# Q and K rearranged through DRAM, V as the stationary operand of the state products, Q and K made by VectorE alone

**Profiler page.** The page is one execution under the profiler, slowest core; times in us unless marked ns, Lnnn a source line. Parts: engine busy times, 40 slices in busy tenths (PEclk is TensorE's granted clock), DMA queues, the critical chain, the costliest instruction groups (busy, mean ns, idle before and its releaser), DMA issues.

```text
span 935.1 us, 13253 instructions
## 1 busy us (share of the span) xinstructions
PE 768.9 (82%) x4864; PEld 736.7 (79%) x4864; DVE 492.5 (53%) x895; ACT 366.3 (39%) x815; POOL 255.6 (27%) x241
## 2 busy tenths in 40 slices
PE   0008879788995888999996788999998587999998
PEld 0008759788995787999996676999998576999998
DVE  7955647576653444766644442856644542121544
ACT  5842526755321324754422132765332131131321
POOL 6144846463112125220113123330102220010100
PEclk9999989899999679999999598999999689999999
DMA  9314434536743542021353543003253543000062
GB/s 296 142 34 127 120 118 144 160 119 222 242 161 111 154 108 93 11 81 56 127 177 102 145 115 97 18 2 134 84 193 106 146 124 123 40 1 1 22 221 79
DMA packets 88433, 106.53 MB, mean 114 GB/s; under 512 B 14544, under 2 KB 81360, under 8 KB 88368
## 3 DMA queue, kind: packets, MB, share of 16 engines
q1 hardware_dynamic: 88368, 105.68, 36.0%
HBM read 72.55 MB, written 14.16 MB: 93 GB/s over the span
## 4 chain that ended last, share of the span: by engine, by line
PE 52%; SPq 21%; DVE 12%; issue 5%; ACT 4%; DMA 4%; POOL 1%; DVEq 0%; ACTq 0%; POOLq 0%
PE bank L1142 51%; SPq L303 18%; SPq L290 2%; DMA out<-out_sb 2%; DVE logr L871 2%; DMA stream<-in_w_tok 1%; DMA region<-qk 1%; DVE hT L1052 1%; SPq L296 1%; DVE phasor L908 1%; DVE logr L867 1%; PE bank L1291 1%; DVE phasor L917 1%; ACT hT L709 1%; DVE phasor L915 1%
## 5 line engine op out<-in xcount | busy, mean ns | idle before, releaser
L1142 PE MATMUL bank<-hT,w_sb 128*128 128x384 f32 x864 | 166.7, 339 | 8.4 <-DVE hT L1052 8.3
L1142 PE MATMUL bank<-uT,w_sb 128*128 128x384 f32 x864 | 170.4, 346 | 3.4 <-DVE uT L1046 3.4
L1142 PEld LDWEIGHTS bank<-hT,w_sb 128*128 128x128 f32 x864 | 151.6, 189 | 11.6 <-DVE hT L1052 11.6
L1142 PEld LDWEIGHTS bank<-uT,w_sb 128*128 128x128 f32 x864 | 156.7, 195 | 4.6 <-DVE uT L1046 3.4
L1142 PE MATMUL bank<-tok,z 128*128 128x384 f32 x864 | 157.7, 337 | 0.0
L1142 PEld LDWEIGHTS bank<-tok,z 128*128 128x128 f32 x864 | 149.5, 188 | 0.0
L1142 PE MATMUL bank<-region 96*128 96x128 f32 x384 | 66.3, 343 | 46.1 <-DMA region<-qk 32.3
L1142 PEld LDWEIGHTS bank<-region 96*128 96x128 f32 x384 | 60.9, 249 | 52.1 <-DMA region<-qk 35.5
L1052 DVE SCALAR_TENSOR_TENSOR hT<-bank,hT 128x384 fp32r<-128x384 f32 x96 | 52.9, 553 | 83.5 <-ACT hT L709 83.4
L551 POOL TENSOR_TENSOR stream<-stream,shrink 128x384 f32<-128x384 f32 x24 | 27.0, 1124 | 254.1 <-DMA stream<-in_k 190.0
L709 ACT ACTIVATE hT<-bank 128x384 fp32r<-128x384 f32 x96 | 46.1, 480 | 86.1 <-PE bank L1142 86.1
(11 more groups left out here) (122 smaller groups left out, 1289.6 us busy)
## 6 DMA issues: line engine op xcount, KB each, us to landing
tok<-w_tok_split SPq DMA_DIRECT2D x48, 768.0 KB, 4.4
region<-stream SPq DMA_DIRECT2D x144, 64.0 KB, 2.4
region<-qk SPq DMA_DIRECT2D x144, 64.0 KB, 2.4
w_tok_split<-tok_part SPq DMA_DIRECT2D x24, 384.0 KB, 3.0
stream<-in_q SPq DMA_DIRECT2D x24, 192.0 KB, 2.6
stream<-in_k SPq DMA_DIRECT2D x24, 192.0 KB, 2.7
w_raw<-in_w SPq DMA_DIRECT2D x12, 384.0 KB, 5.6
stream<-in_v SPq DMA_DIRECT2D x24, 192.0 KB, 3.3
```

The costliest lines, as they stand in the source:

```text
L1142: return t.matmul(o, lhsT, rhs, start=start, stop=stop, is_transpose=turned)
```

**Timings so far.**

| what | value |
|---|---|
| time, median of 2 runs | 937.27 us (931.34 to 943.19) |
| the profiled execution: its time, its span | 936.77 us, 935.1 us |
| busy: TensorE matmul (PE), VectorE (DVE), ScalarE (ACT), GpSimd (POOL) | 768.9, 492.5, 366.3, 255.6 us |
| granted TensorE clock, mean over the span | 0.932 |
| chain that ended last, by engine | PE 52%, SyncE's queue (SPq) 21%, DVE 12%, issue 5%, ACT 4%, DMA 4% |
| of that chain, the issues of line 303 (the DMAs of 64 KB across the partitions) | 17.9% |
| 300 to 360 us (attention of the second batch) | PE busy 49.60 us of 60, clock 0.75 |
| 510 to 575 us (end of the second batch, attention of the third) | PE busy 48.85 us of 65, clock 0.74 |
| 575 to 730 us (mixers of the third batch) | PE busy 141.94 us of 155, clock 0.98 |
| DMA packets, MB moved | 88433, 106.53 |

**Computes.**

```python
a_n = a * min(|a|, 0.999) / (|a| + 1e-6)          # complex, per head, token, feature
for t in range(S):
    state = a_n[t] * state + outer(k[t], v[t])    # complex 48 x 48 state per head
    y[t] = q[t] @ real(state)
u = x + (x.T @ U @ V).T;   x = u + relu(u @ w_ch1) @ w_ch2
theta = x @ w_theta
u = x + w_tok_r @ (x * cos(theta)) + w_tok_i @ (x * sin(theta))
out = u + relu(u @ w_ch)
```

**Patch.** Q and K sit side by side in DRAM and in SBUF, and VectorE makes both, in three operations of 768 columns per chunk; GpSimd makes none. Each of K and Q leaves SBUF in one transfer of 384 KB to a scratch tensor in DRAM and comes back in another with the 96 feature parts on the partitions; the same is done for the gains, which are made and sent earlier. In the state products V is stationary and K moves (96 columns instead of 48), two heads share a block of the bank, ScalarE copies the result to SBUF and TensorE turns it with four transposes. The state update waits for those and no longer by itself for the values. The six output tiles of a batch have storage of their own instead of two buffers in turn. The rank products move from bank 2 to bank 4.

```diff
+    q_sorted = nc.dram_tensor("q_sorted", [C, 2 * G * P, P], F32)
+    k_sorted = nc.dram_tensor("k_sorted", [C, 2 * G * P, P], F32)
+    gain_sorted = nc.dram_tensor("gain_sorted", [2 * G * P, C - 1], F32)
...
-        grow, shrink = sb("grow", [P, 2, D]), sb("shrink", [P, 2, D])
+        scale = sb("scale", [P, 2, 2, D])
         qk_at = nc.sbuf_base
         qk = sb("qk", [P, 6 * D])
-        Qz = [piece.rearrange("p (r m) -> p r m", r=2) for piece in (stream[:, 4 * D:6 * D], qk[:, 0:2 * D])]
-        Kz = [piece.rearrange("p (r m) -> p r m", r=2) for piece in (stream[:, 6 * D:8 * D], qk[:, 2 * D:4 * D])]
+        QKz = [piece.rearrange("p (j r m) -> p j r m", j=2, r=2) for piece in (stream[:, 4 * D:8 * D], qk[:, 0:4 * D])]
+        Qz, Kz = [[both[:, j, :, :] for both in QKz] for j in range(2)]
...
+        out_tile = [out_sb[:, 0, :], out_sb[:, 1, :], tA[:, :], tB[:, :], tC[:, :], tD[:, :]]
...
+        KV = stream[:, 11 * D + H * P:11 * D + H * P + PAIRS * 2 * HD].rearrange("p (j d) -> p j d", j=PAIRS)
...
-            def to_rows(rows, cols, landed):
-
-                for r in range(2):
-                    for i in range(G):
-                        at = r * HD + i * FINE
-                        sp.dma_start(rows[at:at + FINE, :, :], cols(r, i)).then_inc(landed.sem, 16)
-
-            def keys_across(b, c):
-                sp.wait_ge(s_K.sem, s_K.at(b, c + 1))
+            def sort_keys(b, c):
+
+                sp.wait_ge(s_Q.sem, s_Q.at(b, c + 1))
+                sp.dma_start(k_sorted[c].rearrange("(n p) t -> p n t", p=P),
+                             Kz[c % 2].rearrange("p r (i t) -> p (r i) t", i=G)).then_inc(s_k_out[c % 2].sem, 16)
+
+            def sort_queries(b, c):
+
+                sp.wait_ge(s_Q.sem, s_Q.at(b, c + 1))
+                sp.dma_start(q_sorted[c].rearrange("(n p) t -> p n t", p=P),
+                             Qz[c % 2].rearrange("p r (i t) -> p (r i) t", i=G)).then_inc(s_q_out[c % 2].sem, 16)
+
+            def keys_back(b, c):
+                sp.wait_ge(s_k_out[c % 2].sem, s_k_out[c % 2].at(b, c // 2 + 1))
                 if c >= 2:
                     sp.wait_ge(s_score.sem, s_score.at(b, 2 * c - 2))
                 elif b:
                     region_free(b, c)
-                to_rows(KT[c % 2], lambda r, i: Kz[c % 2][:, r, i * P:(i + 1) * P], s_kt_in[c % 2])
-
-            def queries_across(b, c):
-                sp.wait_ge(s_Q.sem, s_Q.at(b, c + 1))
+                sp.dma_start(KT[c % 2][0:2 * HD, :, :], k_sorted[c].rearrange("(n h) t -> n h t", h=H))\
+                    .then_inc(s_kt_in[c % 2].sem, 16)
+
+            def queries_back(b, c):
+                sp.wait_ge(s_q_out[c % 2].sem, s_q_out[c % 2].at(b, c // 2 + 1))
                 if c >= 2:
                     sp.wait_ge(s_yt.sem, s_yt.at(b, c - 1))
                 elif b:
                     region_free(b, c)
-                to_rows(QT[c % 2], lambda r, i: Qz[c % 2][:, r, i * P:(i + 1) * P], s_qt_in[c % 2])
+                sp.dma_start(QT[c % 2][0:2 * HD, :, :], q_sorted[c].rearrange("(n h) t -> n h t", h=H))\
+                    .then_inc(s_qt_in[c % 2].sem, 16)
 
             def region_free(b, c):
 
@@ -325,10 +343,16 @@
                 else:
                     sp.wait_ge(s_ch.sem, s_ch.at(b - 1, 2 * KD))
 
-            def gains_across(b):
-
-                sp.wait_ge(s_gain.sem, s_gain.at(b, 1))
-                to_rows(gain_rows, lambda r, i: gain[:, i, :], s_gain_in)
+            def sort_gains(b):
+
+                sp.wait_ge(s_gain.sem, s_gain.at(b, 2))
+                sp.dma_start(gain_sorted.rearrange("(n p) c -> p n c", p=P),
+                             gain[:, :, :, :].rearrange("p r i c -> p (r i) c")).then_inc(s_gain_out.sem, 16)
+                sp.wait_ge(s_gain_out.sem, s_gain_out.at(b, 1))
+                if b:
+                    sp.wait_ge(s_state.sem, s_state.at(b, 0))
+                sp.dma_start(gain_rows[0:2 * HD, :, :], gain_sorted.rearrange("(n h) c -> n h c", h=H))\
+                    .then_inc(s_gain_in.sem, 16)
...
-                        keys_across(b, c + 1)
+                        keys_back(b, c + 1)
+                        queries_back(b, c + 1)
                         if c + 2 < C:
                             load_v(b, c + 2)
-                        queries_across(b, c + 1)
+                    if c + 2 < C:
+                        sort_keys(b, c + 2)
+                        sort_queries(b, c + 2)
                 if not last:
                     sp.wait_ge(s_Q.sem, s_Q.at(b, C))
-                    sp.wait_ge(s_K.sem, s_K.at(b, C))
...
+                if not last:
+                    sort_gains(b_next)
...
+                    sort_keys(b_next, 0)
+                    sort_queries(b_next, 0)
                     load_qk(b_next, 1)
                     load_v(b_next, 2)
-                    keys_across(b_next, 0)
-                    queries_across(b_next, 0)
-                    gains_across(b_next)
+                    keys_back(b_next, 0)
+                    queries_back(b_next, 0)
                     load_qk(b_next, 2)
-                for n in range(2 * KD - 1):
+                for n in range(KD):
                     store(b, n)
                 if not last:
-                    keys_across(b_next, 1)
-                    queries_across(b_next, 1)
+                    sort_keys(b_next, 1)
+                    sort_queries(b_next, 1)
+                for n in range(KD, 2 * KD - 1):
+                    store(b, n)
+                if not last:
+                    keys_back(b_next, 1)
+                    queries_back(b_next, 1)
                 store(b, 2 * KD - 1)
...
-            def keys(b, c):
-                pool.wait_ge(s_qk_in[c % 2].sem, s_qk_in[c % 2].at(b, c // 2 + 1))
-                pool.wait_ge(s_exp.sem, s_exp.at(b, c + 1))
-                scaled = qk_in[c % 2][:, 1, :]
-                g.tensor_tensor(scaled, scaled, shrink[:, c % 2, :], ALU.mult).then_inc(s_kf.sem, 1)
-                pool.wait_ge(s_kf.sem, s_kf.at(b, c + 1))
-                pool.wait_ge(s_phasor.sem, s_phasor.at(b, c // G * G + G))
-                if c >= 2:
-                    pool.wait_ge(s_ktr.sem, s_ktr.at(b, 2 * c - 2))
-                    pool.wait_ge(s_score.sem, s_score.at(b, 2 * c - 3))
-                elif b and c == 1:
-                    pool.wait_ge(s_ch.sem, s_ch.at(b - 1, KD))
-                elif b:
-                    pool.wait_ge(s_mix.sem, s_mix.at(b - 1, 2 * C - 2))
-                for r in range(2):
-                    ins = g.tensor_tensor(tiles(Kz[c % 2][:, r, :]), tiles(scaled), phasor_of(c, r), ALU.mult)
-                ins.then_inc(s_K.sem, 1)
...
+                if c + 1 < C:
+                    act.wait_ge(s_kv.sem, s_kv.at(b, c + 1))
+                    if c >= 1:
+                        act.wait_ge(s_kv_t.sem, s_kv_t.at(b, c))
+                    a.activation(KV[0:112, :, :], bank[4][0:112, 0:D].rearrange("p (j d) -> p j d", j=PAIRS), ACT.Copy)\
+                        .then_inc(s_kv_sb.sem, 1)
...
-            def queries(b, c):
+            def queries_keys(b, c):
                 dve.wait_ge(s_qk_in[c % 2].sem, s_qk_in[c % 2].at(b, c // 2 + 1))
                 dve.wait_ge(s_exp.sem, s_exp.at(b, c + 1))
-                scaled = qk_in[c % 2][:, 0, :]
-                d.tensor_tensor(scaled, scaled, grow[:, c % 2, :], ALU.mult).then_inc(s_qf.sem, 1)
+                d.tensor_tensor(qk_in[c % 2], qk_in[c % 2], scale[:, c % 2, :, :], ALU.mult).then_inc(s_qf.sem, 1)
                 dve.wait_ge(s_qf.sem, s_qf.at(b, c + 1))
                 dve.wait_ge(s_phasor.sem, s_phasor.at(b, c // G * G + G))
                 if c >= 2:
                     dve.wait_ge(s_score.sem, s_score.at(b, 2 * c - 3))
+                    dve.wait_ge(s_ktr.sem, s_ktr.at(b, 2 * c - 2))
                 elif b and c == 1:
                     dve.wait_ge(s_ch.sem, s_ch.at(b - 1, KD))
                 elif b:
                     dve.wait_ge(s_mix.sem, s_mix.at(b - 1, 2 * C - 2))
                 for r in range(2):
-                    ins = d.tensor_tensor(tiles(Qz[c % 2][:, r, :]), tiles(scaled), phasor_of(c, r), ALU.mult)
+                    ins = d.tensor_tensor(QKz[c % 2][:, :, r, :].rearrange("p j (i t) -> p j i t", i=G),
+                                          qk_in[c % 2].rearrange("p j (i t) -> p j i t", i=G),
+                                          phasor_of(c, r).unsqueeze(1).broadcast_to([P, 2, G, P]), ALU.mult)
                 ins.then_inc(s_Q.sem, 1)
...
 
-                kv, now, total = heads(bank[4][0:2 * HD, 0:D], H), state[0:2 * HD, :, :], state_sum[0:2 * HD, :, :]
-                dve.wait_ge(s_kv.sem, s_kv.at(b, c + 1))
+                def pairs(ap):
+                    return ap.rearrange("p (j e) d -> p j e d", e=2)
+
+                now, total = state[0:2 * HD, :, :], state_sum[0:2 * HD, :, :]
+                kv = bank[2][0:2 * HD, :].rearrange("p (j e d) -> p j e d", e=2, d=64)[:, :, :, 0:HD]
```

(115 more changed lines are left out.)

50 lines of the change are left out of this document (21 added, 29 removed).

**Forecast.** SyncE's queue was taken to bound the attention stages, with a round-trip latency replacing it. 937 - 32 - 18 - 10 + 5 = 882, plus 5 us for sharing with weight loads: 887 us, between 862 and 917 in 8 cases of 10.

**Outcome.** New time over old: 0.9441, so faster.

| | before | after |
|---|---|---|
| time, median | 933.65 us (10 runs, 926.16 to 943.19) | 881.42 us (11 runs, 875.77 to 885.71) |
| ratio, 95% interval | | 0.9441, 0.9408 to 0.9474 |
| span of the profiled execution | 935.1 us | 881.5 us |
| PE, DVE, ACT, POOL busy | 768.9, 492.5, 366.3, 255.6 us | 742.9, 501.4, 375.7, 175.0 us |
| mean granted TensorE clock | 0.932 | 0.963 |

The kernel is 5.6% faster. SyncE's queue has all but left the chain (21 to 1%); the landing of DMAs, VectorE and more of TensorE stand there instead. Two more executions of the kernel after, which the median leaves out, took 869.59 and 880.38 us.

What follows compares the result with a forecast made beforehand.

Steps and rivals of the forecast that it cites:

- main step: Attention stages: SyncE's queue is the bound; twelve issues become four, some 2.5 us, and a round-trip latency takes its place.
- round trip: K and Q out to DRAM and back in the attention loop: put at 12 us, turning once in two chunks.
- 8 us a batch: Attention loop: about 9.3 us a chunk instead of 11, 1.7 us on five chunks, 32 us in all.
- The 11 us: Traced chunk of the third batch before the change: about 11 us read from one set of scores to the next.
- The step from chunk 0 to chunk 1: Before the three later attentions: some 6 of the 8.1 us waits for output tiles go, 18 us in all.
- sharing with the weight loads: First batch: 5 us added to the time because the transfers share with the weight loads.
- The term of 10 us: First batch, where line 303 fills the chain before the first scores: a gain of about 10 us more.
- The wider operations of VectorE fit into its idle time: VectorE: the copies and wider operations fit into its idle time; no time was added for them.
- The transposes: TensorE: twenty times four more transposes at 0.55 us, 11 us, half falling into waits, so 5 us added.

**Why the prediction was right.**

The prediction said 887 us (862 to 917), faster with 0.83; measured were 881.42 us. Its main step was that SyncE's queue bounds the attention stages with twelve issues a chunk, that four issues take it off the path, and that a round trip takes its place. That is what the runs show.

**The main cause: fewer DMA issues on SyncE's queue.** With the transfers through DRAM alone, on the kernel before, the time was 886.40 us, ratio 0.9452, where the whole change has 0.9441. With only the direct transfers put back into the changed kernel it was 912.34 us (0.9761). And with the trip through DRAM kept but each write cut into six, it was 921.49 us (0.9882), at equal bytes over the same path. With the direct transfers put back the queue has 21% of the chain that ended last, as before the change; after it, 1%. An issue of 64 KB takes the queue 0.60 us, twelve 7.5 us a chunk. Ahead of the second chunk of batch two, from 282.37 to 311.01 us, the kernel before works off thirty such transfers, five stores and a load of Q and K, and only 5.5 of these 28.6 us are waits, for output tiles. The Trainium skill, "DMA: Bandwidth & Descriptors", section "Issuing engines are not separate DMA queues", says that the sequencer's time to initiate a DMA is usually small relative to the DMA itself. Here one issue is 0.60 us beside a landing time of 2.4 us, a quarter of it, but twelve in a row outlast it three times, and these decided the time. The Trainium skill, "DMA: Bandwidth & Descriptors", section "Rules for kernel authors", says to coalesce many small transfers into one large one; these runs agree.

**The round trip was put at 12 us; it measured 9.1 us** from Q and K complete (509.26 us) to the next scores (518.33), and scores, masks and making took 5.5 us where 6.6 were assumed. The loop turned in 7.3 us a chunk there and in 7.9 in the mean of the later batches, not in 9.3. The forecast of 8 us a batch for five steps, 1.6 us each, was near all the same: the four steps after the first gave 6.6 us, since they had taken 9.6 us in the mean before and not 11. The 11 us were misread: the scores of the traced chunk begin at 547.82 us and those ahead of it at 538.24, 9.6 us apart; 11.9 us is the step before. Both terms were 1.4 us a chunk too high, and cancel: luck, not a right reading.

**The step from chunk 0 to chunk 1 was mis-sized: 18 us in all were forecast for it, 23 with its fifth of the loop's 8 us a batch; 35 came** (21.0 to 9.2 us, three times). The prediction read only the wait for output tiles there, 8.1 us before each later attention. The step held more: 3.80 us of six issues for the gains, 7.61 us of five stores of which 5.5 us are waits for the output tiles, and twice twelve issues. The transfers alone took it to 14.5 us, the output tiles alone to 15.8 us (919.87 us, ratio 0.9852), the change without its transfers (output tiles, gains sent earlier) to 11.0 us, the whole change to 9.2 us.

**The first batch gave 4.2 us up to the end of its mixing, where 13 were forecast** (8 of the loop, 10 more before the first scores, less 5 for sharing with the weight loads). The term of 10 us has the wrong sign: the first scores begin 7.4 us later than before (77.16 against 69.76 us). VectorE's last phase is ready at 57.6 us and not at 51.9, because GpSimd, free of the keys, splits weights beside VectorE's work on the phases; in every trace in which GpSimd makes K it is ready at 51.8 to 52.0 us, in every one in which VectorE does at 57.6 to 57.7. The five steps after the first scores took 41.9 us against 53.3, which is more than the 8 forecast; the mixer behind them took 2.5 us more.

**"The wider operations of VectorE fit into its idle time" was right for the loop and wrong for the whole.** With K given back to GpSimd and all else as changed, the kernel took 870.95 us, ratio 0.9305, whose interval (0.9253 to 0.9357) lies below that of the whole change (0.9408 to 0.9474). So this part of the change costs about 1.4%. 7.0 of the 9.5 us between the two profiles are there before the first scores.

**The transposes were put at 11 us of TensorE, half of it hidden in waits, so 5 us.** They take 12.0 us of TensorE. With K stationary again the kernel took 876.70 us, 0.938 of the kernel before by its four times (868 to 883 us) and 0.9298 by the two shorter ones, so the new state products cost some 5 to 13 us; the 5 us may stand. The products themselves gained nothing (20.6 us and 12.0 us of turning against 32.2 us).

**Not forecast: the mixers got 1.3 to 2.0 us longer each.** The gains are made earlier, in ScalarE's order ahead of the hidden rows; it then waits for them 17.7 us in three batches, and the hidden rows wait behind it: at 402.12 us TensorE stands 0.63 us for them, where the kernel before has no such wait. From the first product of batch two's mixer to the end of its mixing the kernel before takes 129.7 us and the one with the transfers alone 129.7 us, while four kernels with early gains (the whole change, the direct transfers put back, GpSimd's keys, K stationary) take 131.5 to 131.8 us. The two in which the granted clock had not fallen at the start of this mixer differ by as much: 128.2 us with the output tiles alone, 130.2 us with the writes cut in six. But the last batch, in which no gains are made, took 1.2 us more there too (128.8 to 130.0 us). So early gains explain at most a part, no run moved them alone, and the rest is open. They take 3.8 us of issues out of the first step.

**Clock was not in the sum.** Of the 53.6 us between the profiles 27.6 are less idle time of TensorE and 26.0 less busy time, at more instructions: in the attention of batch two the granted clock rose from 0.81 to 0.92. The forecast counted time between scores, in which both are contained, so it needed no term for the clock.

The mechanism was right; that the sum came within 6 us is in part luck. By stretches of the two profiles, the three later attentions gave 54.5 us where 42 were counted before the transposes, the first batch 4.2 where 13 were, the mixers took 5.1 where nothing was. The errors in the later attentions and elsewhere had opposite signs: the first step gave 12 us more than counted, and the keys on VectorE, the state products and the longer mixers took back what the sum had as nearly free.

**What to carry to other kernels.**

Count the issues of a queue between two uses of a buffer, multiply by the time of one (0.60 us here), and compare with the stage before looking at landing times: for each of K and Q, one transfer of 384 KB out and one back, with a trip of 9.1 us for both, beat six direct ones. An issue that depends on the landing of another costs by its place, even on a queue with free stretches: ten more of 0.5 us each in the loop took back 40 us of the gain. Read the longest step between two stages on the queue's own timeline, stores and small transfers included; several parts of a change may shorten the same step, and their gains need not add (of the 21.0 us here 6.5 us by the transfers, 10.0 us by output tiles and gains together, 11.8 us by all). An engine that is relieved of work starts its next work earlier, and that can fall on a chain that was undisturbed.

**What the runs showed of the hardware that was not expected.**

- VectorE and GpSimd side by side: an operation of VectorE on 128x384 took 0.56 us alone and 2.13 us when one of GpSimd on 128x768 (1.80 us) had begun 0.08 us before. The Trainium skill, "SBUF — State Buffer", section "Who interferes with whom", states that a VectorE instruction with two SBUF inputs contends with a GpSimd instruction that reads SBUF; the trace agrees: the VectorE operation ends 0.41 us after GpSimd's, as if it had run behind most of it. An operation of VectorE with one input was held up as well: 1.79 us instead of 0.36 us at 42.44 us, beside two of GpSimd's.
- Less waiting gave clock back. In the attention of batch two (view of windows, from the end of the mixing to the next mixer: us, PE busy (count), PEld, DVE, ACT, POOL, clock, DMA share, GB/s), before:

```profile
281.00:364.00 83.00, 63.32 (x485) 56.93 (x483) 33.16 (x55) 20.20 (x52) 20.39 (x21) 0.81 0.47 129
```

and after:

```profile
276.80:344.00 67.20, 54.22 (x504) 47.73 (x502) 35.62 (x55) 22.78 (x57) 4.79 (x6) 0.92 0.78 229
```

TensorE does 19 records more in 9.1 us less. A granted clock of 1 is 2.4 GHz, the lower level 1.2 GHz. In batch two of the kernel before, the scores at 292.48 us, after 1.50 us of waiting, take 2.05 us with 1.00 granted; those at 312.81 us, behind waits of 8.08 and 3.62 us, take 3.68 us with 0.52 granted. In the two traces all whole sets of scores that follow a wait of 3 us or more take 3.16 to 3.79 us, and most others 1.95 to 2.15 us.
- A likely next limit, which no run tested, is in the last columns of the same rows: the DMA engines are 0.78 busy in this stretch, where they were 0.47. From 297 to 330 us after the change it is 0.91, at 260 GB/s.
